# Six of twelve tiles' router logits formed on VectorE from tiles read back, in place of transposes and matmuls on TensorE

**Profiler page.** One profiled execution on the slowest core, in us unless ns is written; L12 is line 12 of the kernel. 1 busy time (PEld: TensorE's weight loads), 2 busy tenths in 40 slices (PEclk: granted clock), 3 DMA queues, 4 the chain that ended last, 5 costly groups with the idle time before them and its releaser, 6 DMA issues. The chain is left out here.

```text
span 866.3 us, 12983 instructions
## 1 busy us (share of the span) xinstructions
PE 835.8 (96%) x4635; PEld 748.8 (86%) x4635; DVE 481.0 (56%) x943; ACT 423.4 (49%) x805; POOL 213.8 (25%) x260
## 2 busy tenths in 40 slices
PE   5699999999999999999999999999999999999996
PEld 4689999898989999898989899898998778888884
DVE  2785675652357564325556433744645775798452
ACT  4685664642346363434546333242435454687451
POOL 7884532511143141214132100100000222111210
PEclk9899999999999999999999999999999999999999
DMA  4542443431144352204333220255610398994410
GB/s 162 201 146 77 143 160 122 161 117 51 57 138 138 119 182 78 93 25 149 106 135 117 103 85 25 86 167 210 226 42 37 128 380 303 391 331 144 141 36 26
DMA packets 50141, 119.93 MB, mean 138 GB/s; under 512 B 5047, under 2 KB 5063, under 8 KB 50064
## 3 DMA queue, kind: packets, MB, share of 16 engines
q1 hardware_dynamic: 45760, 108.44, 35.8%
q0 software_dynamic: 2576, 7.39, 2.5%
q10 hardware_dynamic: 1728, 3.15, 0.9%
HBM read 112.67 MB, written 7.08 MB: 138 GB/s over the span
## 5 line engine op out<-in xcount | busy, mean ns | idle before, releaser
L1537 PE MATMUL bank<-xTh,w1h 128*128 128x384 f32 (+2 forms) x544 | 181.1, 333 | 3.7 <-DVE xTl L1279 3.7
L1539 PE MATMUL bank<-xTh,w1l 128*128 128x384 f32 (+2 forms) x544 | 179.3, 330 | 0.0
L1538 PE MATMUL bank<-xTl,w1h 128*128 128x384 f32 (+2 forms) x544 | 179.2, 329 | 0.0
L1537 PE MATMUL bank<-w2h,hTh 128*128 128x512 f32 x384 | 153.9, 401 | 0.0
L1003 ACT ACTIVATE hTh<-bank 128x384 fp32r<-128x384 f32 (+2 forms) x136 | 64.4, 473 | 178.7 <-PE bank L1539 178.5
L1539 PE MATMUL bank<-w2h,hTl 128*128 128x512 f32 x384 | 150.6, 392 | 0.0
L1538 PE MATMUL bank<-w2l,hTh 128*128 128x512 f32 x384 | 150.0, 391 | 0.0
L1293 DVE SCALAR_TENSOR_TENSOR hTl<-bank,hTh 128x384 fp32r<-128x384 f32 (+2 forms) x136 | 72.3, 532 | 110.0 <-ACT hTh L1003 109.4
L1537 PEld LDWEIGHTS bank<-xTh,w1h 128*128 128x128 f32 x544 | 102.9, 189 | 4.9 <-DVE xTl L1279 4.3
L1538 PEld LDWEIGHTS bank<-xTl,w1h 128*128 128x128 f32 x544 | 103.0, 189 | 0.6
L1539 PEld LDWEIGHTS bank<-xTh,w1l 128*128 128x128 f32 x544 | 102.9, 189 | 0.0
(11 more groups left out here) (224 smaller groups left out, 1480.4 us busy)
## 6 DMA issues: line engine op xcount, KB each, us to landing
ring_a<-w1a SPq DMA_DIRECT2D x52, 512.0 KB, 4.0
ring_a<-w2a SPq DMA_DIRECT2D x52, 512.0 KB, 4.3
ring_b<-w1b SPq DMA_DIRECT2D x28, 512.0 KB, 7.8
raw_qk<-qk SPq DMA_DIRECT2D x48, 256.0 KB, 3.1
ring_b_more<-w2b SPq DMA_DIRECT2D x24, 512.0 KB, 6.2
ring_b<-w2b SPq DMA_DIRECT2D x12, 512.0 KB, 5.9
ring_b_more<-w1b SPq DMA_DIRECT2D x8, 512.0 KB, 6.2
raw_v<-v SPq DMA_DIRECT2D x12, 256.0 KB, 2.7
```

Of the source, the lines that this page charges most:

```text
L1537: eng.matmul(o, ah, bh, start=start, stop=False)
L1538: eng.matmul(o, ah, bl, start=False, stop=False)
L1539: return eng.matmul(o, al, bh, start=False, stop=stop)
```

**Starting point.**

| | before |
|---|---|
| time, median of 3 runs | 872.17 us (869.55 to 879.06) |
| the profiled execution | 868.02 us |
| its span | 866.3 us |
| TensorE busy | 835.8 us (96%) |
| VectorE busy | 481.0 us (56%) |
| ScalarE busy | 423.4 us (49%) |
| GpSimd busy | 213.8 us (25%) |
| mean granted TensorE clock | 0.994 |

**Task.**

```python
xn = x / (np.linalg.norm(x, axis=-1, keepdims=True) + 1e-06)
en = expert_emb / (np.linalg.norm(expert_emb, axis=-1, keepdims=True) + 1e-06)
logits = xn @ en.T / tau
expert_idx = np.argmax(logits, axis=1)
...
for e in range(E):
    mask = expert_idx == e
    h = np.maximum(x[mask] @ w1[e], 0.0)
    out[mask] = gate_w[mask, None] * (h @ w2[e])
```

**Patch.** For tiles 0 to 5 (`DOTS` = 6) `turn_x1` keeps only the store, and `logits_x1` is gone. During the chunk after, spread over its steps, each such tile is read back from DRAM into `x1_back` (256 KB), and VectorE makes nine products with sums over its 512 columns: eight with the embeddings, which one DMA has broadcast to all 128 partitions (`emb_b`, 2 MB written in SBUF), and one with itself, for the sum of squares. The eight norms of the embeddings come from ScalarE, one squaring for each. Tiles 6 to 11 are done as before. Four routing buffers move to other addresses to make room, and the scratch memory of GpSimd's DMAs is set to 4096 bytes.

```diff
+    DOTS = FIRST[NC - 2] if near else 0
...
-        if near and u == loads[1]:
+        if near and u == loads[2]:
             yield ("embeddings",)
...
+            if near and u == loads[1]:
+                yield ("emb_square", f)
...
+    def with_dots(mixture, c):
+
+        steps = []
+        for g in range(FIRST[c - 1], FIRST[c]):
+            steps += [("load_x1", g)] + [None] * 2 + [("dot", g, k) for k in range(EB + 1)]
+        room = sum(s[0] == "tick" for s in mixture) - 36
+        ticks = given = 0
+        for step in mixture:
+            yield step
+            if step[0] == "tick":
+                ticks += 1
+                while given < len(steps) and given * room < (ticks - 8) * len(steps):
+                    if steps[given]:
+                        yield steps[given]
+                    given += 1
...
+        if DOTS and 0 < uses[together[0]][0] < NC - 1:
+            mixture = list(with_dots(mixture, uses[together[0]][0]))
...
+                elif kind == "load_x1":
+                    g = step[1]
+                    once.wait_ge(lg_out, g)
+                    once.wait_ge(stored[g], 16)
+                    eng.dma_start(x1_back[:, :], x1[g * P:(g + 1) * P, :]).then_inc(x1_back_in, 16)
+                elif kind == "up" and near and step[1:] == (1, 0, 0):
+                    eng.dma_start(emb_b[:, :, :], emb.unsqueeze(0).broadcast_to([P, EB, D])).then_inc(emb_b_in, 16)
...
+                elif kind == "emb_square":
+                    e = step[1]
+                    once.wait_ge(emb_b_in, 16)
+                    once.wait_ge(emb_b_ss, e)
+                    eng.activation(x1_back[:, :], emb_b[:, e, :], ACT.Square,
+                                   accum_out=emb_norm[:, 0, e:e + 1]).then_inc(emb_b_ss, 1)
...
                     eng.dma_start(x1[g * P:(g + 1) * P, :], acc[:, t, :]).then_inc(stored[g], 16)
-                    if g:
-                        once.wait_ge(x1_sq, g)
-                        once.wait_ge(x1_lg, g)
+                    if g < DOTS:
+                        continue
...
+                elif kind == "dot":
+
+                    _, g, k = step
+                    once.wait_ge(x1_back_in, 16 * (g + 1))
+                    with_, into = (emb_b[:, k, :], work[:, g, k:k + 1]) if k < EB else (x1_back[:, :], xsum[:, g:g + 1])
+                    once.wait_ge(dve_chain, dotted[0])
+                    dotted[0] = link(eng.tensor_tensor_reduce(
+                        out=x1T[:, :, :].rearrange("p k t -> p (k t)"), in0=x1_back[:, :], in1=with_, scale=1.0, scalar=0.0,
+                        op0=ALU.mult, op1=ALU.add, accum_out=into))
+                    if k == EB:
+                        once.wait_ge(dve_chain, dotted[0])
+                        eng.tensor_tensor(raw_logits[:, g, :], work[:, g, :], emb_norm[:, 2, :], ALU.mult).then_inc(lg_out, 1)
...
-                elif kind == "turn_x1":
+                elif kind == "turn_x1" and step[1] >= DOTS:
...
-    nc = bacc.Bacc("TRN2", target_bir_lowering=False, num_devices=1)
+    nc = bacc.Bacc("TRN2", target_bir_lowering=False, num_devices=1, dynamic_dma_scratch_size=4096)
```

More of the change, by code:

```diff
@@ L232, in mixture_order @@
             yield ("up", u, f, 0)
-            if near and u == loads[1] and f == 4:
+            if near and u == loads[1]:
+                yield ("emb_square", f)
+            if near and u == loads[2] and f == 4:
                 yield ("turn_e",)
@@ L236, in mixture_order @@
                 yield ("turn_x1", FIRST[c] - 1)
-            if first_of_chunk and c and f == 1:
+            if first_of_chunk and c and f == 1 and FIRST[c] > DOTS:
                 yield ("logits_x1", FIRST[c] - 1)
@@ L262, in mixture_order @@
                     yield ("turn_x1", FIRST[c] + t - 1)
-                if last_of_chunk and t and part == 5:
+                if last_of_chunk and t and part == 5 and FIRST[c] + t > DOTS:
                     yield ("logits_x1", FIRST[c] + t - 1)
@@ L308, in mixture_order @@
                     yield ("up_b", 1, 1, k)
+    def with_dots(mixture, c):
[12 more added lines that the diff above has]
+                    given += 1
+        assert given == len(steps)
     plan = [] if near else [("embeddings",), ("turn_e",)]
@@ L360, in gated_sink_attention_moe_moe @@
     kept_nth = {n: k + 1 for k, n in enumerate(n for n in range(UNITS) if has_sinks(n // PAIRS))}
-    misc_users = [s for s in plan if s[0] in ("embeddings", "turn_e", "turn_sinks", "turn_x1", "logits_x1")]
+    misc_users = [s for s in plan if s[0] in ("embeddings", "turn_e", "turn_sinks", "logits_x1")
+                  or s[0] == "turn_x1" and s[1] >= DOTS]
     misc_no = {s: n for n, s in enumerate(misc_users)}
@@ L384, in tile_nth, with turned_nth @@
         return tiles_before[u] + t - uses[u][2] + 1
+    def turned_nth(g):
+        return max(g + 1 - DOTS, 0)
     def last_use(c):
@@ L425, in gated_sink_attention_moe_moe @@
         e8 = sb("e8", [P, 3, EB], F32)
-        ended = sb("ended", [P, SLOTS, EB], F32)
         slot_e = sb("slot_e", [P, 3, SLOTS], F32)
         steer = sb("steer", [P, 3, SLOTS], I32)
-        begun = sb("begun", [P, G, SLOTS + 1], F32)
         mod_b = sb("mod_b", [P, G], BF16)
         parts_b = sb("parts_b", [P, 3, G], BF16)
-        sent = sb("sent", [P, 3, G, SLOTS], BF16)
         slot_gate = sb("slot_gate", [P, SLOTS], F32)
@@ L437, in gated_sink_attention_moe_moe @@
         slot_in = sb("slot_in", [P, 2, SLOTS], I32)
-        there = sb("there", [P, G, P], BF16)
         e_pick = sb("e_pick", [P, EB], F32)
@@ L492, in gated_sink_attention_moe_moe @@
             sink_t = sb("sink_t", [96, P], F32R, where)
+            x1_back = sb("x1_back", [P, D], F32, where)
+            emb_b = sb("emb_b", [P, EB, D], F32, where)
+            emb_norm = sb("emb_norm", [P, 3, EB], F32, where)
         where.close()
@@ L508, in gated_sink_attention_moe_moe @@
         hsTl = sb("hsTl", [P, FT, P], F32R, second)
+        there = sb("there", [P, G, P], BF16, second)
+        ended = sb("ended", [P, SLOTS, EB], F32, second)
+        begun = sb("begun", [P, G, SLOTS + 1], F32, second)
+        sent = sb("sent", [P, 3, G, SLOTS], BF16, second)
         if near:
@@ L550, in gated_sink_attention_moe_moe @@
         dve_chain = sem("dve_chain")
+        emb_b_in, x1_back_in, emb_b_ss, emb_b_rt = (sem(n) for n in ("emb_b_in", "x1_back_in", "emb_b_ss", "emb_b_rt"))
         route_consts, shifted, expd = sem("route_consts"), sem("shifted"), sem("expd")
@@ L921, in act_program @@
                     eng.activation(misc_bank[0:EB, 0:D], emb_in, ACT.Square, accum_out=emb_sq[:, 0:1]).then_inc(emb_ss, 1)
+                    if near:
+                        once.wait_ge(emb_b_ss, EB)
                     once.wait_ge(emb_ss, 1)
                     eng.activation(emb_sq[:, 1:2], emb_sq[:, 0:1], ACT.Sqrt).then_inc(emb_rt, 1)
+                    if near:
+                        eng.activation(emb_norm[:, 1, :], emb_norm[:, 0, :], ACT.Sqrt).then_inc(emb_b_rt, 1)
+                elif kind == "emb_square":
[4 more added lines that the diff above has]
+                                   accum_out=emb_norm[:, 0, e:e + 1]).then_inc(emb_b_ss, 1)
                 elif kind == "split_qk":
@@ L1010, in act_program @@
                     eng.dma_start(x1[g * P:(g + 1) * P, :], acc[:, t, :]).then_inc(stored[g], 16)
-                    if g:
-                        once.wait_ge(x1_sq, g)
-                        once.wait_ge(x1_lg, g)
+                    if g < DOTS:
+                        continue
+                    if g > DOTS:
+                        once.wait_ge(x1_sq, turned_nth(g - 1))
+                        once.wait_ge(x1_lg, turned_nth(g - 1))
                     elif near:
                         once.wait_ge(turned_e, 1)
+                        once.wait_ge(lg_out, DOTS)
                     squares = h_sb[:, 0:D] if EARLY and g == G - 1 else x1T[:, :, :].rearrange("p k t -> p (k t)")
@@ L1018, in act_program @@
                     if g < G - 1:
-                        once.wait_ge(turned_x1, g + 1)
-                        once.wait_ge(x1_sq, g + 1)
+                        once.wait_ge(turned_x1, turned_nth(g))
+                        once.wait_ge(x1_sq, turned_nth(g))
                         eng.copy(x1T[:, :, :], misc_bank[:, :].rearrange("p (k t) -> p k t", k=KT)).then_inc(x1_cp, 1)
@@ L1023, in act_program @@
                     _, a, z = step
-                    once.wait_ge(x1_sq, z)
+                    once.wait_ge(lg_out, DOTS)
+                    once.wait_ge(x1_sq, turned_nth(z - 1))
                     eng.activation(norm[:, a:z], xsum[:, a:z], ACT.Sqrt).then_inc(normed, 1)
@@ L1150, in dve_program @@
             links = [0]
+            dotted = [0]
             def linked(instruction):
@@ L1218, in dve_program @@
                     eng.tensor_scalar(emb_in, emb_in, emb_sq[:, 1:2], None, ALU.mult).then_inc(emb_n, 1)
+                    if near:
```

(23 more changed lines are left out.)

**After the run.** Run time went down by 1.2%.

| | before | after |
|---|---|---|
| time, median | 871.44 us (4 runs) | 859.43 us (859.01 to 864.12, 4 runs) |
| ratio after to before | | 0.9883, 95% interval 0.9842 to 0.9923 |
| span of the profiled execution | 866.3 us | 857.7 us |
| TensorE busy | 835.8 us | 829.2 us |
| VectorE busy | 481.0 us | 524.3 us |

The change makes the kernel faster by 1.2%, some 10 us. In later runs beside the experiments the kernel before had medians of 869.77 us (25 runs) and 869.34 us (19 runs), so 10 us is nearer than the 12 between the two medians of the table.

What follows compares the result with a forecast made beforehand. TensorE, busy without a gap, was taken to bound the kernel where the change acts. Removed work of 8.0 us less about 1 us of new waits gave 7 us off about 871: 864 us, with 859 to 870 holding it 8 times in 10.

Steps and rivals of the forecast that it cites:

- What TensorE gives up: On TensorE, for six tiles: four transposes (0.44 us) and eight logits passes (0.90 us) leave each tile, 8.0 us in all.
- What VectorE takes on: On VectorE, over two chunks: 54 products with sums, 0.65 to 0.75 us each, some 38 us; about 62% busy.
- The slack of some 4 us: At TensorE: three PSUM banks give it some 4 us of slack when a dot delays a low part of `h`.
- New waits: Waits added by dots, read-backs and the 2 MB broadcast on the weights' queue: put at 1 us or so in all.
- The sum: Whole kernel: 7 us faster, from about 871 us, giving 864 us.
- the base: The time of the kernel before, from which the gain was taken off: about 871 us.
- The likeliest class: Whole kernel: a time within 1% of before, chance 0.53; faster by over 1% had 0.37, slower by over 1% 0.10.
- The strongest way to the other side: Dots waiting for read-back or broadcast hold VectorE; 0.3 us of each of 54 reaches TensorE: 16 lost less 8 gained, 880 us.

**Why the prediction was right, and what it missed.**

The main cause: six tiles' transposes and logits matmuls left a TensorE stream that has hardly a gap. Between the stores of the first and the last finished tile the kernel took 466.5 us before and 458.1 us after; with only TensorE's removed work put back, unread, and all of the new VectorE work kept, it took 466.5 us again, and the whole kernel 869.7 us, beside 859.43 us with the change and 869.77 us for the kernel before in the same series.

- **What TensorE gives up: 8.0 us forecast, 8.4 us measured.** The forecast read the cost from the starts of neighbouring matmuls (0.44 us for a tile's four transposes, 0.90 us for its eight logits passes), not from busy times. With the transposes alone put back, the stage took 460.9 us, which prices them at 2.8 us for six tiles (2.6 forecast) and the logits matmuls at 5.6 us (5.4 forecast). The trace lists the four logits matmuls of a tile as eight passes, each with a weight load of its own. They stream only 8 columns, and yet one costs 0.90 / 8 = 0.11 us, as much as a transpose pass of 128 columns. This points to the load of a 128x128 operand, which both have, as what is paid; no run varied the load by itself. By the Trainium skill, page "TensorE: Matmul & The Clock Gate", section "LDWEIGHTS (loading the stationary operand)", a load of 128 columns takes about 128 / 1.2 = 107 ns; an estimate by that page is 12 times 107 ns a tile, 7.7 us for six. The trace agrees, with 1.34 us a tile by the spacing of the starts.
- **What VectorE takes on: off the path as forecast, but dearer and denser than stated.** The forecast was 54 dots, products with sums of 128x512, at 0.65 to 0.75 us each, some 38 us in all, and VectorE at 62%. A dot takes 0.68 us alone, but 0.82 us on average over 45 of them, as some wait for GpSimd (the last section has the rows). VectorE's busy time from 200 to 500 us rose by 44.9 us, to 65%. From 250 to 300 us it was busy 75%, as the dots keep to part of each chunk and the neighbouring work is uneven. TensorE waited for nothing from 200 to 500 us. With each dot made twice, VectorE, then 95% busy from 250 to 300 us, made TensorE wait 4.0 us in all, and the stage grew by 5.2 us. The slack of some 4 us that the forecast gave TensorE stands in none of the rows it cites; waits of up to 2.3 us with the dots made twice show that it can be used up.
- **New waits: 1 us forecast, none found.** This deduction was too large. The read-backs of the tiles were in place before the dots, with 0.5 us of idle time in all ahead of 45 of them, and the 2 MB broadcast of the embeddings landed in 7.1 us without a new wait of TensorE.
- **A term left out: the scratch memory of GpSimd's DMAs.** The change sets it to 4096 bytes, to make room in SBUF, and the forecast gave that no time and no reason. With this setting put into the kernel before alone, the span ends 3.7 us after the start of the last scatter, in place of 5.9 us. From the first store to the end of the span it takes 661.5 and 660.7 us in two traces, in place of 663.2. A fit of the times against each run's mean granted clock gives 1.2 us, and some 2 us by an estimate that allows for the low clock of the longer end. What the program does in that end stays open.
- **The sum.** The forecast was 8.0 less 1 = 7 us. From the first store to the end of the span the kernels differ by 663.2 - 652.3 = 10.9 us, of which 8.4 are the stage's and 2.3 the end's; the fit at equal mean clock gives 9.5 us. The measured 859.43 us lies at the low edge of the range 859 to 870, below the 864 named. Some 1.5 us of that miss are the base, about 871 us, where the kernel before had medians of 869.77 and 869.34 us in its later runs, and some 3 us are the gain. That the time still lies inside the range, by 0.4 us, is in part luck. The likeliest class, within 1%, was missed as well: the ratio is 0.9883. The two steps that failed are the deduction for new waits and the omitted setting; both made the forecast too cautious. The mechanism and the price of TensorE's work were right.
- **The strongest way to the other side**, 0.3 us of each dot reaching TensorE for 880 us, did not happen: the first set of dots made no wait, and a second set, 54 more in the same places, cost the stage 5.2 us, or 0.1 us each.

**What to carry to other kernels.**

Where one engine's stream has no gaps, price what leaves it by the spacing of the starts around it, and do not count passes with few columns as cheap: here one of 8 columns cost 0.11 us, as one of 128 did. That hit 8 us to within half a microsecond. Put the work on an engine whose idle time is spread through the same stretch, one short instruction at a time, and look at its busy share where the work lands and not over the whole: 75% was free and 95% was not. Price every line of a change, also one that only makes room: a buffer setting was worth some 2 us here. And before a time is corrected by a mean clock, ask whether the change moves that mean itself, as a shorter end did here.

**What the runs showed of the hardware that was not expected.**

Dots slow down beside GpSimd, and the order of the starts decides. From the timelines of VectorE and GpSimd from 200 to 500 us in the kernel after, the 25 dots that overlap no GpSimd instruction take 0.68 us, none over 0.69. Of the 29 that overlap one, ten stay at 0.69 us or less, and the others take up to 1.28 us. One such dot and the GpSimd instruction that lies over it:

```profile
259.81 1.23 DVE L1283 CUSTOM_DVE_ANT_0 x1T<-x_back,emb_b 128x512 f32<-128x512 f32 x1
...
263.03 0.68 DVE L1283 CUSTOM_DVE_ANT_0 x1T<-x_back 128x512 f32<-128x512 f32 x1
```

```profile
259.45 1.04 POOL L869 TENSOR_TENSOR s_sb<-s_sb,expsum 128x512 f32<-128x512 f32 x1 [5.04 <-DVE expsum L1344]
```

GpSimd ends at 260.49 us; a dot of 0.68 us that began only then would end at 261.17, and this one ended at 261.04. So do the others: all 19 slowed dots began while a GpSimd instruction was under way, and each took 0.68 us and what was left of that instruction, less 0.13 us, to within 0.02 us. Of the ten that were not slowed, four met only the last 0.15 us or less of one, and six began first. Then it is GpSimd that takes longer:

```profile
275.75 0.68 DVE L1283 CUSTOM_DVE_ANT_0 x1T<-x_back,emb_b 128x512 f32<-128x512 f32 x1
```

```profile
275.89 1.14 POOL L838 TENSOR_TENSOR k_l<-raw_qk,qk_h 128x256 fp32r<-128x256 f32 x1 [1.15 <-ACT qk_h L982]
```

The same GpSimd instruction takes 0.74 us in six places where VectorE, as it begins, is idle or works on an operand in PSUM, and 0.80 to 1.26 us in the five where a dot that began before it ran on for 0.19 us or more.

By the Trainium skill, page "SBUF — State Buffer", section "Who interferes with whom", a VectorE instruction with two SBUF inputs contends with a GpSimd instruction that reads SBUF. These rows agree with that.

The granted clock of the first 70 us differs from execution to execution and moves the whole kernel. In the trace with TensorE's work put back it was 0.50 (1.2 GHz) from 50 to 70 us, and tile 0 was stored at 217.0 us in place of 205.4. From 200 to 500 us it was 1.00 (2.4 GHz) in each trace. TensorE was busy 31.75 of the first 50 us in the kernel after, with gaps while it waited for the attention's inputs, and all of each window from 200 to 500 us.
